# Turned tiles in places of their own, and the order of factor, exponential and combine turns in a fused attention and mixture kernel

### Which function is being tuned?

```python
x = attention(q, k, v, proj)             # x: (1536, 512)
logits = x @ phi                         # (1536, 32)
d = np.exp(logits - logits.max(0, keepdims=True))
d /= d.sum(0, keepdims=True) + 1e-09
slot_input = (d.T @ x).reshape(E, S_per_e, D)
for e in range(E):
    h = np.maximum(slot_input[e] @ w1[e], 0.0)
    slot_out[e] = h @ w2[e]
c = np.exp(logits - logits.max(1, keepdims=True))
c /= c.sum(1, keepdims=True) + 1e-09
x = c @ slot_out
h = x @ w_in
g = h * (1.0 / (1.0 + np.exp(-1.702 * h)))
out = g @ w_out
```

### What does the change do?

The second group of four turned tiles gets a buffer of its own, the place of a weight load that now waits for `logits(1)`; TensorE turns tiles 4 to 11 in one go and then does `logits(1)` and `logits(2)`. Among the slot sums, the factor's product and the turn of the last logits come ahead of `sum_slots(1)`, and the matmul that sums the weights comes ahead of `sum_slots(2)`. VectorE does the combine maximum and subtraction and the reciprocal ahead of the second slot part. ScalarE does the combine exponential ahead of the first hidden copy, and the sigmoid (with its table load) behind the first `take_c`. `turn_c` goes between the first two expert turns and behind the second and third pair of experts. The copy of the expert sum is done in two halves, and two groups of warm-up matmuls are left out.

```diff
--- before.py
+++ after.py
@@ -145,6 +145,7 @@
         REUSE = (0, 2, 4, 1, 6, 7, 8, 5)
         at[0] = X_AT
         x_t = part(4 * HD).rearrange("p (b c s) -> p b c s", b=4, c=CH)
+        x_turned = [x_t, arena[:, Z_AT:Z_AT + 4 * HD].rearrange("p (b c s) -> p b c s", b=4, c=CH), x_t]
         l_raw = part(NT // NQ * P).rearrange("p (g n) -> p g n", n=P)
         at[0] = X_AT
         hid = part(2 * HR).rearrange("p (w n) -> p w n", w=2)
@@ -365,7 +366,7 @@
                 pe.wait_ge(xt_taken[b], g + 1)
             for c in range(CH):
                 for j in range(NQ):
-                    last = nc.tensor.matmul(ps[j * QUAD:(j + 1) * QUAD, L_BANK + g, 0:P], phi_sb[:, c, :], x_t[:, j, c, :],
+                    last = nc.tensor.matmul(ps[j * QUAD:(j + 1) * QUAD, L_BANK + g, 0:P], phi_sb[:, c, :], x_turned[g][:, j, c, :],
                                             start=(c == 0), stop=(c == CH - 1))
             last.then_inc(lt_ready, 1)
 
@@ -373,9 +374,9 @@
 
             b = tile % 4
             eng.wait_ge(xt_ready, tile + 1)
-            if tile >= 4:
-                eng.wait_ge(lt_ready, tile // NQ)
-            copy(x_t[:, b, :, :], ps[:, b, :].rearrange("p (c s) -> p c s", c=CH)).then_inc(xt_taken[b], 1)
+            if tile >= 2 * NQ:
+                eng.wait_ge(lt_ready, 1)
+            copy(x_turned[tile // NQ][:, b, :, :], ps[:, b, :].rearrange("p (c s) -> p c s", c=CH)).then_inc(xt_taken[b], 1)
 
         def take_y(eng, copy, g, w):
 
@@ -507,6 +508,7 @@
             sp.wait_ge(o_ready, HEADS)
             sp.dma_start(win_first, win_d[:, :, 0:BANK]).then_inc(win_first_got, DMA)
             sp.wait_ge(o_back, HEADS)
+            sp.wait_ge(lt_ready, 2)
             for n in range(SLOTS - 2, WOUT0 + 2):
                 if n == WIN0:
                     sp.wait_ge(hid_ready, slot_of(WOUT0) // 2 + 1)
@@ -770,11 +772,9 @@
             pe.wait_ge(phi_in, DMA)
             logits(pe, 0)
             transpose_o(HEADS - 1)
-            for tile in range(4, 2 * NQ):
+            for tile in range(NQ, NT):
                 x_transposes(tile)
             logits(pe, 1)
-            for tile in range(2 * NQ, NT):
-                x_transposes(tile)
             logits(pe, 2)
 
             for g in range(NG - 1):
@@ -785,15 +785,15 @@
             pe.wait_ge(m_steps, 3)
             nc.tensor.transpose(ps[0:1, ROW_BANK, 0:P], m_low, ident[:, :]).then_inc(row_ready, 1)
             sum_slots(0)
-            sum_slots(1)
             pe.wait_ge(row_steps, 2)
             nc.tensor.matmul(ps[:, ROW_BANK, 2 * P:2 * P + 1], row_less, ones[0:1, 0:1], start=True, stop=True)\
                 .then_inc(col_ready, 1)
             turn_logits(NG - 1)
-            sum_slots(2)
+            sum_slots(1)
             pe.wait_ge(weight_ready, 1)
             nc.tensor.matmul(ps[:, ROW_BANK, 0:SL], d_weight.broadcast_to([P, P]), stack_i, start=True, stop=True)\
                 .then_inc(d_summed, 1)
+            sum_slots(2)
             for y in range(2):
                 pe.wait_ge(slot_sums_taken[y], 1)
                 for c in (2 * y, 2 * y + 1):
@@ -847,6 +847,7 @@
             expert_up(0)
             expert_up(1)
             expert_turn(0)
+            turn_c(0)
             expert_turn(1)
             for e in range(0, E, 2):
                 for x in (e, e + 1):
@@ -856,20 +857,18 @@
                 if e + 2 < E:
                     expert_turn(e + 2)
                     expert_turn(e + 3)
-                if e == 0:
-                    turn_c(0)
+                if e + 6 == E:
+                    turn_c(1)
                 if e + 4 == E:
-                    turn_c(1)
-            turn_c(2)
-            warm(4, 1)
+                    turn_c(2)
             pe.wait_ge(ct_taken, 1)
-            pe.wait_ge(acc_taken, 1)
             for c in range(CH):
+                if c % 2 == 0:
+                    pe.wait_ge(acc_taken, c // 2 + 1)
                 last = nc.tensor.matmul(ps[:, OUT_T_BANK[c // 2], (c % 2) * P:(c % 2 + 1) * P], acc_sb[:, c * P:(c + 1) * P],
                                         stack_i.unsqueeze(1).broadcast_to([P, NQ, SL]), start=True, stop=True)
                 if c % 2:
                     last.then_inc(out_t_ready, 1)
-            warm(4, 2)
 
             def direct_g(s):
 
@@ -1030,20 +1029,22 @@
                 act.wait_ge(ct_ready, n + 1)
                 nc.scalar.copy(c_t[:, n * BANK:(n + 1) * BANK], ps[:, TURN_BANK[n], :]).then_inc(c_high, 1)
 
-            take_hidden(0)
             act.wait_ge(c_steps, 2)
             nc.scalar.activation(c_abs, c_abs, ACT.Exp).then_inc(c_exped, 1)
+            take_hidden(0)
+            take_hidden(1)
+            take_c(0)
             nc.scalar.activation(spare, ones[:, 0:1], ACT.Sigmoid)
-            take_hidden(1)
             for e in range(E):
                 if e + 2 < E:
                     take_hidden(e + 2)
-                if e == 1:
-                    take_c(0)
-            take_c(1)
+                if e + 5 == E:
+                    take_c(1)
+                if e + 3 == E:
+                    take_c(2)
             act.wait_ge(down_done, E)
-            nc.scalar.copy(acc_sb, ps[:, 7, :]).then_inc(acc_taken, 1)
-            take_c(2)
+            for y in range(2):
+                nc.scalar.copy(acc_sb[:, 2 * y * P:2 * (y + 1) * P], ps[:, 7, 2 * y * P:2 * (y + 1) * P]).then_inc(acc_taken, 1)
             take_out_t(act, nc.scalar.copy, 1)
 
             def round_w(fi):
@@ -1194,16 +1195,21 @@
                                     ps[0:1, ROW_BANK, 0:P].rearrange("p (j s) -> p j s", s=SL), ALU.subtract)\
                 .then_inc(row_steps, 1)
             nc.vector.tensor_reduce(d_sum, d_t, axis=AX.XY, op=ALU.add).then_inc(sum_ready, 1)
+            dve.wait_ge(la_ready, NG)
+            nc.vector.tensor_reduce(c_max, la, axis=AX.X, op=ALU.max).then_inc(c_steps, 1)
             dve.wait_ge(sum_ready, 1)
             dve.wait_ge(factor_ready, 1)
             nc.vector.tensor_scalar(d_weight, d_sum, d_factor, None, ALU.mult).then_inc(weight_ready, 1)
-            dve.wait_ge(slot_sums, 1)
-            nc.vector.tensor_scalar(slot_part[:, 2 * P:4 * P], ps[:, SUM_BANK[1], 0:2 * P], d_factor, None, ALU.mult)\
-                .then_inc(slot_sums_taken[1], 1)
             dve.wait_ge(d_summed, 1)
             nc.vector.tensor_scalar(d_high, ps[:, ROW_BANK, 0:SL], EPS, None, ALU.add).then_inc(d_steps, 1)
             dve.wait_ge(d_steps, 1)
             nc.vector.reciprocal(d_recip, d_high).then_inc(d_steps, 1)
+            dve.wait_ge(c_steps, 1)
+            nc.vector.tensor_tensor(c_abs, la, c_max.unsqueeze(2).broadcast_to([P, NT, SL]), ALU.subtract)\
+                .then_inc(c_steps, 1)
+            dve.wait_ge(slot_sums, 1)
+            nc.vector.tensor_scalar(slot_part[:, 2 * P:4 * P], ps[:, SUM_BANK[1], 0:2 * P], d_factor, None, ALU.mult)\
+                .then_inc(slot_sums_taken[1], 1)
             dve.wait_ge(d_steps, 2)
             for y in range(2):
                 dve.wait_ge(slot_ready, y + 1)
@@ -1211,11 +1217,6 @@
                                         ps[:, SLOT_BANK[y], 0:2 * SL].rearrange("p (c s) -> p c s", c=2),
                                         d_recip.unsqueeze(1).broadcast_to([P, 2, SL]), ALU.mult).then_inc(slot_taken, 1)
 
-            dve.wait_ge(la_ready, NG)
-            nc.vector.tensor_reduce(c_max, la, axis=AX.X, op=ALU.max).then_inc(c_steps, 1)
-            dve.wait_ge(c_steps, 1)
-            nc.vector.tensor_tensor(c_abs, la, c_max.unsqueeze(2).broadcast_to([P, NT, SL]), ALU.subtract)\
-                .then_inc(c_steps, 1)
             dve.wait_ge(c_exped, 1)
             nc.vector.tensor_reduce(c_sum, c_abs, axis=AX.X, op=ALU.add).then_inc(c_steps, 1)
             dve.wait_ge(c_steps, 3)
@@ -1232,6 +1233,9 @@
                 tail = c_t[2 * QUAD:P, n * BANK:(n + 1) * BANK]
                 nc.vector.tensor_tensor(tail, ps[2 * QUAD:P, TURN_BANK[n], :], tail, ALU.subtract).then_inc(ct_taken, 1)
 
+            dve.wait_ge(c_steps, 6)
+            nc.vector.tensor_copy(c_four.rearrange("p t (j s) -> p t j s", j=NQ),
+                                  c_abs.unsqueeze(2).broadcast_to([P, NT, NQ, SL])).then_inc(c_ready, 1)
             for e in range(E):
                 dve.wait_ge(sel_ready, e + 1)
                 dve.wait_ge(hid_zeroed, max(1, e))
@@ -1239,15 +1243,9 @@
                     hid_t[:, e % 2, :, e * SPE:(e + 1) * SPE].rearrange("p (j i) s -> p i j s", j=NQ),
                     ps[:, 4 + e % 2, 0:HR].rearrange("p (i j s) -> p i j s", j=NQ, s=SL)[:, :, :, e * SPE:(e + 1) * SPE],
                     0.0, None, ALU.max).then_inc(sel_taken, 1)
-                if e == 1:
-                    dve.wait_ge(c_steps, 6)
-                    nc.vector.tensor_copy(c_four.rearrange("p t (j s) -> p t j s", j=NQ),
-                                          c_abs.unsqueeze(2).broadcast_to([P, NT, NQ, SL])).then_inc(c_ready, 1)
-                if e == 3:
```

(5 more changed lines are left out.)

### What does the profiler show before the change?

The page is one execution under the profiler, slowest core; times in us unless marked ns, Lnnn a source line. Parts: engine busy times, 40 slices in busy tenths (PEclk is TensorE's granted clock), DMA queues, the critical chain, the costliest instruction groups (busy, mean ns, idle before and its releaser), DMA issues.

```text
span 436.0 us, 8321 instructions
## 1 busy us (share of the span) xinstructions
PE 425.8 (98%) x3005; PEld 317.4 (73%) x3005; DVE 277.1 (64%) x615; ACT 239.0 (55%) x480; POOL 132.3 (30%) x102
## 2 busy tenths in 40 slices
PE   7999999999999999999999899999999999999996
PEld 7777676686776777777766654468888888888885
DVE  3868776677767676686763531069986856656661
ACT  5877877778778787777863331158742322132121
POOL 3758755586556865578000000000000000000000
PEclk9999999999999999999999999999999999999999
DMA  5564554545645456357518699990000200020002
GB/s 172 177 218 142 190 192 122 173 134 193 194 119 176 135 188 192 114 166 250 177 48 297 230 371 398 402 390 38 0 2 0 98 0 2 0 97 2 0 2 96
DMA packets 28185, 64.28 MB, mean 147 GB/s; under 512 B 3072, under 2 KB 7168, under 8 KB 28160
## 3 DMA queue, kind: packets, MB, share of 16 engines
q1 hardware_dynamic: 28016, 63.55, 42.6%
q10 hardware_dynamic: 144, 0.39, 0.3%
HBM read 57.84 MB, written 3.15 MB: 140 GB/s over the span
## 4 chain that ended last, share of the span: by engine, by line
PE 92%; DVE 3%; ACT 2%; DMA 1%; issue 1%; SPq 0%; ACTq 0%
PE ps L621 17%; PE ps L643 15%; PE ps L633 13%; PE ps L925 10%; PE ps L927 10%; PE ps L926 10%; PE ps L834 3%; PE ps L813 3%; PE ps L902 3%; PE ps L611 2%; DMA arena<-in_qk 1%; DVE low_raw L1099 1%; ACT arena L952 1%; PE ps L652 1%; PE ps L693 1%; PE ps L889 1%
## 5 line engine op out<-in xcount | busy, mean ns | idle before, releaser
L1099 DVE TENSOR_REDUCE low_raw<-ps 128x1 f32<-128x768 f32 x96 | 91.5, 953 | 59.2 <-PE ps L621 57.9
L952 ACT ACTIVATE arena<-ps,exp_bias,exp_scale 128x768 f32<-128x768 f32 x96 | 95.3, 993 | 13.8 <-DVE exp_scale L1102 10.5
L621 PE MATMUL ps<-stack_b,stack_a 128*128 128x384 f32 (+1 forms) x380 | 91.4, 362 | 1.3 <-ACT arena L952 1.2
L946 ACT COPY arena<-ps 128x384 f32<-128x384 f32 x144 | 63.8, 478 | 34.1 <-PE ps L633 34.1
L621 PEld LDWEIGHTS ps<-stack_b,stack_a 128*128 128x128 f32 (+1 forms) x380 | 61.8, 189 | 25.1 <-ACT arena L952 23.7
L633 PE MATMUL ps<-const,arena 128*128 128x128 f32 x576 | 78.9, 272 | 0.4 <-ACT arena L946 0.3
L925 PE MATMUL ps<-w_high,g_high 128*128 128x512 f32 x192 | 74.8, 390 | 0.0
L927 PE MATMUL ps<-w_high,g_low 128*128 128x512 f32 x192 | 74.7, 389 | 0.0
L926 PE MATMUL ps<-w_low,g_high 128*128 128x512 f32 x192 | 74.7, 389 | 0.0
L633 PEld LDWEIGHTS ps<-const,arena 128*128 128x128 f32 x576 | 68.7, 140 | 4.5 <-ACT arena L952 0.5
L1068 ACT ACTIVATE arena<-ps 128x512 f32<-128x512 f32 x48 | 28.5, 599 | 75.1 <-PE ps L902 74.9
(11 more groups left out here) (135 smaller groups left out, 406.6 us busy)
## 6 DMA issues: line engine op xcount, KB each, us to landing
ring_lo<-in_moe_w SPq DMA_DIRECT2D x6, 2048.0 KB, 12.3
ring_lo<-in_moe_w SPq DMA_DIRECT2D x12, 1024.0 KB, 5.3
arena<-in_qk SPq DMA_DIRECT2D x31, 384.0 KB, 3.5
arena<-in_moe_w SPq DMA_DIRECT2D x3, 2048.0 KB, 8.1
arena<-in_v SPq DMA_DIRECT2D x16, 192.0 KB, 2.4
ring_lo<-in_moe_w_in SPq DMA_DIRECT2D x2, 1536.0 KB, 15.6
out<-ring_lo SPq DMA_DIRECT2D x12, 256.0 KB, 2.1
x_sb<-in_moe_w SPq DMA_DIRECT2D x2, 1024.0 KB, 6.5
```

The source lines that it names most:

```text
L621: last = nc.tensor.matmul(s_ps[p % 2][:, c, :], a[r][0:used, rows], b[r][0:used, cols], start=(a is stack_a1), stop=(a is stack_a2))
L946: nc.scalar.copy(probs_t[:, place(r, p), b * HALF:(b + 1) * HALF, :], ring[b].rearrange("p (a s) -> p a s", a=HALF)).then_inc(t_taken[b], 1)
L952: nc.scalar.activation(probs[:, p % 2, :].rearrange("p (c s) -> p c s", c=2), s_ps[p % 2], ACT.Exp, bias=exp_bias[:, r, p:p + 1], scale=ex ...
L1099: nc.vector.tensor_reduce(low, s_ps[p % 2], axis=AX.XY, op=ALU.min).then_inc(min_found, 1)
```

### What were the times without the change?

| what | value |
|---|---|
| median of 3 runs | 437.91 us (437.36 to 438.06) |
| profiled execution | 437.85 us, its span 436.0 us |
| PE busy | 425.8 us, 98% |
| DVE busy | 277.1 us, 64% |
| ACT busy | 239.0 us, 55% |
| chain that ended last | PE 92%, DVE 3%, ACT 2%, DMA 1%, issue 1% |
| HBM | 140 GB/s over the span |

### What was predicted before the run?

TensorE was taken as the engine ending last at almost every step; savings of 1.75 + 0.2 + 0.55 + 0.1 = 2.6 us, less 0.2 us for the weight stream, gave 435.5 us, with 434.8 to 436.5 holding it 8 times in 10.

### Faster or slower?

Change in run time: -0.58%.

The changed kernel takes 435.31 us (median of 6 runs, 435.11 to 435.51) against 437.96 us for the kernel before beside it (6 runs, 437.36 to 438.06): a ratio of 0.9942, 95% interval 0.9929 to 0.9955, so 0.6% faster. The prediction was 435.5 us. The profiled execution took 435.5 us, with a span of 433.7 us against 436.0.

What follows compares the result with a forecast made beforehand.

Steps and rivals of the forecast that it cites:

- The turned tiles: Between logits(0) and logits(2): both VectorE copies of turned tiles hide under other TensorE work, 2 x 0.87 = 1.75 us saved.
- The order of the slot sums: Combine stage: 0.48 us product no longer ahead of sum and reciprocal, but maximum and subtraction ahead on VectorE; 0.2 us saved.
- The first expert turns: Start of the experts: the turn of c fills TensorE's 0.58 us wait for the second hidden copy; 0.55 us saved.
- The end: End of the experts: last turn of c inside costs 0.44 us; halved sum copy, no warm-up matmuls; net 0.1 us saved.
- The weights: Weight stream: second w_in load lands at 287.1 us against 286.8 needed after the change; 0.2 us taken off the gain.
- The strongest way to the other side: Delayed 2 MB load pushes every later weight load by 4.7 us; 441.2 us in all; slower was given 0.04.

### Why was the prediction right?

The time came out as predicted, 435.31 us measured and 435.5 forecast, and the main cause was the one named; but two smaller terms had the wrong sign. The terms were off by +0.35, -0.50, +0.25, -0.27 and +0.20 us of gain; that these errors cancel to within 0.1 us is luck.

**The main cause.** The second four turned tiles have a buffer of their own, so TensorE no longer stops twice for a VectorE copy between turns and logits. With that part alone the kernel took 435.69 us against 437.69, ratio 0.9948 (0.9931 to 0.9965); with everything but that part it took 437.49 us, ratio 0.9993 (0.9984 to 1.0003). From the end of the first group of logits to the end of the third it takes 5.96 us in place of 8.06, and these 2.10 us are most of the 2.43 us that the traces show for the whole change.

**The turned tiles were forecast at 1.75 us and gave 2.10.** The prediction took twice the visible gap (a 0.70 us copy with 0.16 us of issue). It left out that a stretch of matmuls cut into pieces is longer than the same matmuls in one run: 5.86 us in four pieces with two stops, 5.48 us without a stop. The page "TensorE: Matmul & The Clock Gate" of the Trainium skill has a reason for such a cost (section "Step-by-step: what each phase is for"): in a stream the drain of one matmul hides under the next, and a single one can't hide it. The trace agrees in the direction, with its 0.38 us; how much of that is drain no run here shows.

**The order of the slot sums was forecast to save 0.2 us and cost 0.30.** This step failed. The prediction looked at VectorE alone, where a 0.48 us product had stood ahead of the sum and the reciprocal. But TensorE's next work also waits for ScalarE's product of the first slot half, and that waits for the last group of slot sums. In the new order the matmul that sums the weights (0.34 us) stands ahead of that group, and the two groups before it no longer run as one (2.00 us in place of 1.86). So ScalarE's product starts 0.48 us later than with the old order (247.18 against 246.70 us, with the third group of logits ended at 241.66 us in both); sum and reciprocal being done early gives back 0.18 us. With the old order put back into the changed kernel the experts start 6.85 us after the logits, as before the change, and not 7.15; the time was 434.9 us, ratio 0.9933 (0.9916 to 0.9949), too near for the times to tell.

**The first expert turns were forecast at 0.55 us and gave 0.80.** The mechanism was right. The gap of 0.58 us before the second turn is filled, and here too the pieces run together. With the turn of c put back behind the first pair the stretch is 12.62 us, against 12.30 with the whole change and 13.10 before: 0.32 us belong to the turn's place once ScalarE's order is changed, 0.48 us to ScalarE's order. Before, the 0.42 us exponential and the sigmoid's table load (1.28 us, and 0.20 us for the sigmoid) had stood between the first and the second hidden copy. The Trainium skill, "ScalarE: Activation LUTs", section "What ACT_TABLE_LOAD costs", puts a switch at 1283 ns for the load and some 1380 ns of drain. The trace has the 1.28 us and no such drain: the load starts 0.02 us behind the exponential, and the next activation 0.01 us behind the load.

**The end was forecast to save 0.1 us and cost 0.17.** This step failed too. The prediction charged 0.44 us for the last turn of c inside the experts and so counted about 0.54 us of gain behind them. Against the kernel before, the 0.44 us held, but for another reason: the second turn of c has gone from behind the last pair's turns, where it covered the relu that TensorE waits for, to a place where nothing waits, and the third now covers that relu. Behind the experts the gain was 0.27 us: counted from the last expert product, the product with w_in starts 0.55 us earlier, but it takes 2.02 us on the chain in place of 1.79. It now starts from a stop; that this makes it longer is read from the trace and was not tested. With the old end put back into the changed kernel, the stretch from the third pair of experts to the product with w_out is 27.97 us, against 27.93 with the new end and 27.76 in the kernel before. So the end by itself is worth 0.04 us, and 0.21 us were lost by the second turn's earlier place, which the prediction had put at nothing.

**The weights were forecast to take back 0.2 us and took nothing.** The delayed 2 MB load moved into idle time of the DMA queues. The strongest way to the other side, that its delay is passed on to every later load, is false: held back 7.6 us in the kernel before, it changed the time by a ratio of 1.0001 (0.9992 to 1.0011), and only 0.5 us of the delay reached the w_in loads. The term itself was mis-sized: the prediction let the queue gain 0.9 us, and the w_in loads left 1.60 us earlier (267.85 against 269.45 us), since most loads ahead of them are issued when TensorE frees their places. The second w_in load took 16.6 us to land in both, so it landed near 286.1 us; TensorE's weight load that needs it comes at about 286.4. That leaves a slack of some 0.35 us, an estimate from these rows, where the prediction had the load 0.3 us late. The slack before was some 0.9 us (landed at 287.8, needed near 288.7) and not the 1.4 us of the prediction. How close it is shows with the old slot order put back: a weight load of TensorE there waits 0.20 us for the second w_in load, which costs its chain nothing yet.

The sum by the chains is -2.10 + 0.30 - 0.80 + 0.17 = -2.43 us, where the prediction had -1.75 - 0.2 - 0.55 - 0.1 + 0.2 = -2.4. The 2.10 us show in the times as well; the other parts rest on the traces alone, one trace of each kernel.

### What carries over to other kernels?

When the main engine stops for a copy between two groups of the same work, a second buffer can be worth more than the visible gap (here 2.10 us against 1.72), since the pieces also run together. Before a matmul is moved ahead of a group, list every engine whose next work waits for that group's end: a product on another engine may be the later one. A transfer that is pushed into idle time of its queue can cost nothing, if those behind it wait for something else; look where the first load that doesn't wait leaves, since it is there that the rest of the delay eats slack.

### What did the runs show of the hardware?

Thirty-two turns in one run took 3.49 us on the chain, in two runs of sixteen 1.76 and 1.91 us; 64 instructions of logits took 1.99 us in one run, in two runs of 32 1.08 and 1.11 us. From the end of VectorE's copy to the first matmul there were 0.14 us each time; behind ScalarE there were 0.04 us in some places (its product of the slot sums) and 0.14 in others (its copy of the expert sum).

The table load between exponential and sigmoid took 1.28 us in both kernels, with 0.02 us before it and 0.01 us behind it.

TensorE's clock didn't fall where the warm-up matmuls were left out. A window of the changed kernel (its bounds and length in us; then TensorE, weight loads, VectorE, ScalarE, GpSimd busy; granted clock; DMA share; GB/s):

```profile
281.00:283.00 2.00, 1.48 (x11) 1.35 (x12) 0.42 (x1) 0.86 (x3) 0.00 (x0) 1.00 1.01 415
```

TensorE was busy for 1.48 of the 2.00 us from 281 to 283, and the granted clock stayed at 1.00, the higher of its two levels, 2.4 GHz.
